# A scored mixture-of-experts layer whose second product is made by token, with the next router's scores as extra weight columns

**Profiler page.** How to read it: one execution, slowest core, us unless ns; L and a number is a source line. 1 busy time by engine, 2 the same in 40 slices (tenths; PEclk the granted TensorE clock), 3 DMA queues, 4 the chain that set the end, 5 groups by cost and what they waited for, 6 DMA issues and landing times.

```text
span 805.4 us, 17899 instructions
## 1 busy us (share of the span) xinstructions
PE 670.8 (83%) x6792; PEld 628.7 (78%) x6792; DVE 655.9 (81%) x1241; ACT 480.0 (60%) x673; POOL 214.4 (27%) x183
## 2 busy tenths in 40 slices
PE   0525252099999999949999999999999999999997
PEld 0313131088888888839999999999999999999997
DVE  7999999999999999967869657756898696676672
ACT  7698888567766766453666555545644544544541
POOL 3200000011111111004343466632344322233422
PEclk9865655589999999968999999999999999999999
DMA  7221311018933323456766565667655765765640
GB/s 192 70 62 44 89 44 30 0 51 147 174 119 107 117 88 107 147 104 218 247 222 196 203 202 196 225 195 245 211 200 187 253 211 187 238 212 190 239 148 30
DMA packets 78342, 123.77 MB, mean 154 GB/s; under 512 B 12986, under 2 KB 60582, under 8 KB 78096
## 3 DMA queue, kind: packets, MB, share of 16 engines
q1 hardware_dynamic: 71120, 106.43, 43.8%
q0 software_dynamic: 7168, 16.64, 5.8%
HBM read 111.30 MB, written 13.75 MB: 155 GB/s over the span
## 4 chain that ended last, share of the span: by engine, by line
PE 50%; DVE 4%; DMA 1%; issue 1%; ACT 0%; POOL 0%; POOLq 0%; SPq 0%; DVEq 0%
PE banks L1281 22%; PE banks L1343 15%; PE banks L1326 8%; PE banks L1256 2%; PE banks L1266 1%; DMA raw<-w1b 1%; DVE mix_spot L1548 1%; DVE w_lo L899 1%; PE banks L1263 1%; DMA xbuf<-mix_y,to_scatter 0%; PE banks L1248 0%; DVE mix_hT_lo L1647 0%; PE banks L1238 0%; DVE mix_y L1671 0%; DVE mix_entry L1573 0%
## 5 line engine op out<-in xcount | busy, mean ns | idle before, releaser
L1281 PE MATMUL banks<-mix_xT_hi,w_hi 128*128 128x240 f32 x576 | 159.6, 277 | 0.6 <-DVE mix_xT_lo L1656 0.6
L1281 PE MATMUL banks<-mix_xT_lo,w_hi 128*128 128x240 f32 x576 | 158.7, 276 | 0.0
L1281 PE MATMUL banks<-mix_xT_hi,w_lo 128*128 128x240 f32 x576 | 158.1, 274 | 0.0
L1382 ACT ACTIVATE mix_hT_hi<-banks 128x480 fp32r<-128x480 f32 x96 | 54.8, 571 | 111.5 <-PE banks L1281 109.2
L709 PE MATMUL banks<-sq,ident 128*128 128x288 f32 x104 | 48.0, 643 | 81.0 <-ACT sq L626 81.0
L1281 PEld LDWEIGHTS banks<-mix_xT_hi,w_hi 128*128 128x128 f32 x576 | 108.9, 189 | 0.9 <-issue 0.8
L1281 PEld LDWEIGHTS banks<-mix_xT_hi,w_lo 128*128 128x128 f32 x576 | 109.1, 189 | 0.0
L1281 PEld LDWEIGHTS banks<-mix_xT_lo,w_hi 128*128 128x128 f32 x576 | 109.0, 189 | 0.0
L1647 DVE SCALAR_TENSOR_TENSOR mix_hT_lo<-banks,mix_hT_hi 128x480 fp32r<-128x480 f32 x96 | 62.7, 653 | 55.8 <-ACT mix_hT_hi L1382 55.7
L709 PEld LDWEIGHTS banks<-sq,ident 128*128 128x128 f32 x104 | 31.8, 317 | 95.9 <-ACT sq L626 62.0
L1343 PE MATMUL banks<-w_hi,mix_hT_hi 128*128 128x384 f32 (+1 forms) x256 | 89.7, 350 | 1.2 <-DVE mix_hT_lo L1647 1.2
(11 more groups left out here) (236 smaller groups left out, 1696.6 us busy)
## 6 DMA issues: line engine op xcount, KB each, us to landing
raw<-w1b SPq DMA_DIRECT2D x16, 1536.0 KB, 7.7
raw<-w2b SPq DMA_DIRECT2D x16, 1536.0 KB, 6.9
raw<-w1a SPq DMA_DIRECT2D x8, 1536.0 KB, 7.6
raw<-w2a SPq DMA_DIRECT2D x8, 1536.0 KB, 7.8
ring<-a SPq DMA_DIRECT2D x9, 864.0 KB, 5.0
qk<-q SPq DMA_DIRECT2D x48, 96.0 KB, 2.3
qk<-k SPq DMA_DIRECT2D x48, 96.0 KB, 2.3
vt<-v SPq DMA_DIRECT2D x24, 192.0 KB, 2.5
```

The source lines that it names most:

```text
L1281: last = pe.matmul(pU[g % TURNS][:, n * N:(n + 1) * N], w1p[m][:, b, c, f * P:(f + 1) * P], xT[s][:, c, 0:N], start=(c == 0 and (s, m) == ...
L1382: act.activation(hT[0][:, 2 * g:2 * g + 2, 0:N], pU[g % TURNS][:, 0:2 * N].rearrange("p (c t) -> p c t", c=2), ACT.Relu).then_inc(ph.h_hi, 1)
```

**Old kernel.**

| | before |
|---|---|
| median of three runs | 809.02 us (807.45 to 809.70) |
| profiled execution | 807.12 us, span 805.4 us |
| TensorE matmul busy | 670.8 us (83%) |
| VectorE busy | 655.9 us (81%) |
| ScalarE busy | 480.0 us (60%) |
| GpSimd busy | 214.4 us (27%) |
| DMA | 123.77 MB, mean 154 GB/s |

**Task.**

```python
# attention: B=4, H=8, S=768, D=48; x becomes [3072, 384]
for t in range(S):
    new_re = ar * S_re - ai * S_im          # a normalised: scale = min(|a|, 0.999) / (|a| + 1e-6)
    new_im = ar * S_im + ai * S_re
    S_re, S_im = new_re + k[t] (x) v[t], new_im
    y[t] = q[t] @ S_re
# first mixture: E=8 experts, D=384, F=1024; w1 [E, 384, 1024], w2 [E, 1024, 384]
xc = x[x @ w_skip > 0]
e = argmax(xc @ w_gate); gate = softmax(xc @ w_gate)[e]
out[do_compute] = xc + gate * (relu(xc @ w1[e]) @ w2[e])
# second mixture, on the result x of the first, same sizes, its own w1 and w2
logits = (x / |x|) @ (emb / |emb|).T / tau
e = argmax(logits); gate = softmax(logits)[e]
out = gate * (relu(x @ w1[e]) @ w2[e])
```

**Patch.** The second weights of the first mixture get 8 more columns for each expert, w2[e] times the normalised embedding of the second router, so that a product by token with 392 columns gives both the 384 channels and the 8 logits. The first mixture then uses the function of the second for its second layer, and the copy by ScalarE, the turning back and the small products are gone. The extra columns are made during the running product: a transposed copy of the second weights (an additional input, laid out outside the kernel) is loaded expert by expert to an unused part of `A`, TensorE multiplies it with the embedding, ScalarE copies the result, TensorE turns it, ScalarE copies it again, and it is stored to `scoring` in DRAM. Each slot of the first mixture loads its 8 columns beside its second weights.

```diff
+    scoring = nc.dram_tensor("scoring", [E, P, FC, E], F32, kind="Internal").ap()
...
-        wr2 = sbuf(outer, "wr2", [P, KC, E])
...
+        wr2 = sbuf("wr2", [P, KC, QUAD])
+        scores = sbuf("scores", [P, E, FC, E])
...
+        def w2_buffer(e):
+            return A[:, e % 2, PSEG:SEG, :].rearrange("p s t -> p (s t)")
+
+        held = w2_buffer(0)[:, 0:E // QUADS * F]
...
             for g in range(RING, GROUPS):
                 load(g)
+                e = g - RING
+                if e >= 2:
+                    sp.wait_ge(scored, e - 1)
+                sp.dma_start(w2_buffer(e).rearrange("p (c f) -> p c f", c=KC),
+                             w2a_t[e].rearrange("(c p) f -> p c f", p=P)).then_inc(w2_loaded[e % 2], 16)
+            sp.wait_ge(scores_copied, 1)
+            sp.dma_start(scoring.rearrange("e p c k -> p e c k"), scores[:, :, :, :]).then_inc(scoring_stored, 16)
             sp.wait_ge(route_loaded, 32)
             sp.wait_ge(gap_set, 1)
...
-            pool.wait_ge(added[0], starts[2])
+            pool.wait_ge(scores_turned, 1)
             pool.memset(A[LANE1 // 2:LANE1, :, PSEG:SEG, :], 1.0).then_inc(gap_set, 1)
...
                 if EARLY + 2 <= g + 1 < GROUPS:
                     negate(g + 1)
+                if g == GROUPS - 2:
+                    act.wait_ge(scored, E)
+                    for n in range(E // QUADS):
+                        act.copy(held[:, n * F:(n + 1) * F].rearrange("p (h f) -> p h f", h=2),
+                                 banks[:, 3 + 2 * n:5 + 2 * n, :]).then_inc(scores_held, 1)
+                if g == GROUPS - 1:
+                    act.wait_ge(scores_turned, 1)
+                    for n in range(E // QUADS):
+                        last = act.copy(scores[:, n * QUADS:(n + 1) * QUADS].rearrange("p i c k -> p c i k"),
+                                        banks[:, 3 + 2 * n:5 + 2 * n, :].rearrange("p b (c i k) -> p (b c) i k", i=QUADS,
+                                                                                   k=QUAD)[:, :, :, 0:E])
+                    last.then_inc(scores_copied, 1)
             spread_last()
...
+            def score(e):
+                if e == 0:
+                    pe.wait_ge(emb_copied, 1)
+                pe.wait_ge(w2_loaded[e % 2], e // 2 * 16 + 16)
+                rows = slice(e % QUADS * QUAD, (e % QUADS + 1) * QUAD)
+                for half in range(2):
+                    for c in range(KC):
+                        low = c * F + half * F // 2
+                        last = pe.matmul(bank[3 + e // QUADS * 2 + half][rows, 0:F // 2], wr2[:, c, :],
+                                         w2_buffer(e)[:, low:low + F // 2], start=(c == 0), stop=(c == KC - 1))
+                last.then_inc(scored, 1)
+
+            def turn_scores():
+                pe.wait_ge(scores_held, 2)
+                for n in range(E // QUADS * FC):
+                    last = pe.transpose(bank[3 + n // 4][:, n % 4 * P:(n % 4 + 1) * P], held[:, n * P:(n + 1) * P],
+                                        ident[:, :])
+                last.then_inc(scores_turned, 1)
...
             for g in range(EARLY, GROUPS):
+                if g > RING:
+                    score(g - RING - 1)
                 pe.wait_ge(squared, g + 1)
                 if g > EARLY:
                     pe.wait_ge(rooted, g)
...
+            score(E - 1)
+            turn_scores()
...
-                if g == 5:
+                if g == 2:
                     dve.wait_ge(emb_T, 1)
-                    dve.tensor_copy(wr2[:, :, :], bank[7][:, 0:KC * E].rearrange("p (c e) -> p c e", c=KC))
+                    dve.wait_ge(wr2_clear, 1)
+                    dve.tensor_copy(wr2[:, :, 0:E], bank[7][:, 0:KC * E].rearrange("p (c e) -> p c e", c=KC))
                     dve.wait_ge(wr_clear, 1)
                     for hh in range(2):
                         rows = slice(LANE1 * hh, LANE1 * hh + D)
-                        dve.tensor_copy(turner[rows, :, 2 * D + E + 1:],
-                                        bank[5 + hh][rows, 0:G * E].rearrange("p (g e) -> p g e", g=G))
+                        last = dve.tensor_copy(turner[rows, :, 2 * D + E + 1:],
+                                               bank[5 + hh][rows, 0:G * E].rearrange("p (g e) -> p g e", g=G))
+                    last.then_inc(emb_copied, 1)
...
-        self.raw2 = sbuf("raw2", [P, FC, DM])
+        self.raw2 = sbuf("raw2", [P, FC, DM + E])
         self.hi1, self.lo1 = (sbuf(f"w1_{part}", [P, 2, KC, F], F32R) for part in ("hi", "lo"))
-        self.hi2, self.lo2 = (sbuf(f"w2_{part}", [P, 2, FC, DM], F32R) for part in ("hi", "lo"))
+        self.hi2, self.lo2 = (sbuf(f"w2_{part}", [P, 2, FC, DM + E], F32R) for part in ("hi", "lo"))
...
-        sp.dma_start(self.raw2[:, :, :], w2).then_inc(ph.loaded2, 16)
+        sp.dma_start(self.raw2[:, :, 0:w2.shape[2]], w2).then_inc(ph.loaded2, 16)
+        if ph.scored:
+            sp.dma_start(self.raw2[:, :, w2.shape[2]:], ph.scoring[bass.ds(e, 1)].rearrange("e p c k -> p (e c) k")
+                         ).then_inc(ph.loaded2, 16)
...
+    def part2(self, ph, w, half):
+        n = w.shape[1] // 2
+        return w[:, half * n:(half + 1) * n, 0:ph.width]
...
     def hi_part2(self, act, slot, half):
-        act.wait_ge(slot.ph.loaded2, slot.j * 16 + 16)
-        act.copy(self.part(self.hi2[:, slot.b], half), self.part(self.raw2[:, :, :], half)
-                 ).then_inc(slot.ph.hi2_ready, 1)
+        ph = slot.ph
+        act.wait_ge(ph.loaded2, (slot.j * 16 + 16) * (2 if ph.scored else 1))
+        act.copy(self.part2(ph, self.hi2[:, slot.b], half), self.part2(ph, self.raw2[:, :, :], half)
+                 ).then_inc(ph.hi2_ready, 1)
...
+        self.width = weights[1].shape[2] + (E if self.scored else 0)
...
-            def turn_y(slot, s):
-                ph = slot.ph
-                pe.wait_ge(ph.yT_ready, slot.j * 2 + 2)
-                for c in range(KC):
-                    last = pe.transpose(turns[s][:, c * P:(c + 1) * P], yT[:, c, s * P:(s + 1) * P], ident[:, :])
-                if ph.scored:
-                    for c in range(KC):
-                        last = pe.matmul(turns[s][:, DM:DM + E], yT[:, c, s * P:(s + 1) * P], wr2[:, c, :],
-                                         start=(c == 0), stop=(c == KC - 1))
-                last.then_inc(ph.y_turned, 1)
...
-                    if before is not None and before.ph.scored and g < SUB:
-                        turn_y(before, g)
                 if (ph.n, slot.at) in ((0, 3), (1, 3)):
                     rank_tokens(phases[ph.n + 1])
                 if (ph.n, slot.at) in ((1, 0), (1, 5)):
                     pe.wait_ge(weighed, 2 if slot.at == 0 else 3)
                 pe.wait_ge(ph.lo2_ready, slot.j * 2 + 2)
-                if ph.scored:
-                    by_channel(slot, before, nxt)
-                else:
-                    by_token(slot, before, nxt)
+                by_token(slot, before, nxt)
...
-            def by_channel(slot, before, nxt):
-                ph, N, b = slot.ph, slot.ph.CAP, slot.b
-                for f in range(FC):
-                    wait_hidden(slot, f)
-                    for c in range(KC):
-                        for s, m in PASSES:
-                            last = pe.matmul(turned(c)[:, 0:N], w2p[m][:, b, f, c * P:(c + 1) * P], hT[s][:, f, 0:N],
-                                             start=(f == 0 and c % 2 == 0 and (s, m) == PASSES[0]),
-                                             stop=(f == FC - 1 and (s, m) == PASSES[-1]), skip_group_check=True)
-                        if f == FC - 1 and c in (1, KC - 1):
-                            last.then_inc(ph.y_made, 1)
-                    if f in (2, 4) and nxt is not None:
-                        turn_next(before, nxt, f // 2 - 1)
-                    list_part(ph, slot, f)
-
             def by_token(slot, before, nxt):
                 ph, b = slot.ph, slot.b
                 for half, m in enumerate(ph.sizes):
-                    pe.wait_ge(before.ph.y_ready, before.j * SUB + (half + 1))
+                    if before is not None:
+                        pe.wait_ge(before.ph.y_ready, before.j * SUB + (half + 1))
                     for f in range(FC):
                         if half == 0:
                             wait_hidden(slot, f)
                         for s, w in PASSES:
-                            last = pe.matmul(pD[0:m, half, 0:DM], hT[s][:, f, half * P:half * P + m], w2p[w][:, b, f, :],
+                            last = pe.matmul(pD[0:m, half, 0:ph.width], hT[s][:, f, half * P:half * P + m],
+                                             w2p[w][:, b, f, 0:ph.width],
                                              start=(f == 0 and (s, w) == PASSES[0]),
                                              stop=(f == FC - 1 and (s, w) == PASSES[-1]))
...
-            def keep_y(slot):
-                ph, N = slot.ph, slot.ph.CAP
```

(69 more changed lines are left out.)

**Effect.** Change in run time: -0.45%.

The changed kernel takes 804.9 us (median of nine runs, 802.81 to 805.77) against 808.17 us for the one before (nine runs, 806.17 to 809.70). The ratio is 0.9955, with a 95% interval of 0.9943 to 0.9967: 3.3 us less, faster by 0.45%.

The account below looks back on a forecast made before the run. TensorE was taken to set the first mixture's pace and VectorE to be full in the running product; 809 us less 10.8 gained over eight slots plus 4.5 of price gave 803 us, range 798 to 809.

Parts of the forecast that it names:

- the two sides of the sum: Whole kernel: 10.8 us gained over the first mixture's eight slots, against 4.5 us lost, mainly in the running product.
- The gain of a slot: First mixture, paced by TensorE: a slot should fall from 18.82 to 17.5 us, 1.35 us less.
- The sum over the slots: First mixture: 1.35 us less in each of eight slots, 10.8 us in all.
- The price: Making the extra columns in the running product, with the fill at its end, should cost 4.5 us in all.
- Late sums: Running product: TensorE's sums may come late to ScalarE; no separate size, part of the 4.5 us.
- The late fill: End of the running product: GpSimd's fill in `A`, at least 5.21 us, waits for turned scores, may end behind the last group.
- The third named cause: Running product: queue loads of 7.8 and 5.0 us fill 12.8 of 13.5 us a group; ring's loads may come late.
- TensorE was said to get nearly full: Running product: an expert's scores add 9.2 us to TensorE's 5.2 us in a group of 13.5 us.
- The way to slower: Running product: late sums or loads hold VectorE 2 us in each of eight groups, giving 817 us; slower had chance 0.11.

**Why the prediction was right, and which of its terms was too large.**

The forecast was 803 us, 798 to 809, with 0.77 for faster; measured were 804.9 us against 808.17, a ratio of 0.9955 (0.9943 to 0.9967). The direction and the two sides of the sum were right, but the fall was 3.3 us where about 6 were forecast. The kernel is faster because TensorE sets the pace of the first mixture, and a plain slot there fell from 18.82 to 17.28 us when the turning back and the small products left it. It is faster by only 3.3 us because making the extra columns costs 4.5 us, most of it in the running product.

- **The gain of a slot was right, even a little low.** It was said that a slot of the first mixture would fall from 18.82 to 17.5 us. It fell to 17.28 us: the hidden half lost 2.01 us with the turning and the small products, and the second layer by token with 392 columns took 0.47 us more than by channel.
- **The sum over the slots was too large; this is the term that missed.** Eight times 1.35 us, 10.8 us, was forecast. With the columns made and not used the kernel took 812.74 us, so their use is worth 812.74 - 804.9 = 7.8 us. Not every slot gained. Six did, 9.2 us together. The first has no result ahead of it to turn back, and its second layer took 0.45 us more. The slot in which VectorE makes the spots of the second mixture's lists took 19.79 us against 19.82 before. The turning of the eighth slot's result stood behind the mixture's last slot, where 1.3 us were gained. That makes 10.1 us in the trace. Against the kernel that makes the columns and does not use them this stretch gave 10.2 us, but the whole span only 8.2: the attention began 0.9 us later with the same running product, and 1.0 us went behind the mixture, 0.6 of it in a load of weights queued behind the routing table.
- **The slot with the spots gained nothing for a reason that the prediction did not have.** VectorE's 3.55 us of spots stand ahead of the third and fourth low parts of the hidden values. Before, the third was done about 2.5 us before TensorE needed it. Without the turning TensorE is there 2.0 us sooner, and by token it needs that part 2.8 us after the hidden half, where by channel it needed it after 5.0. With the spots moved behind the low parts, and the list products that need the spots moved with them, the slot took 18.26 us, 1.55 us less: the spots held it up. How much of the wait comes from the lost turning and how much from the new order, no run separates.
- **The price was right in size, which is partly luck, and partly right in cause.** It was put at 4.5 us without being worked out from its causes; made and not used, the columns cost 812.74 - 808.21 = 4.5 us; in that trace the attention began 3.6 us later than before the change. Two causes of the three named are there. Late sums: between 30 and 165 us VectorE waited 1.9 us for ScalarE in the kernel before and 4.5 in the changed one (3.4 to 4.6 in the five traces with the changed kernel's order), since the first expert's product stood ahead of the sums of squares and waited for the embedding; VectorE came 2.05 us late to its last copy. With the sums ahead of the product those waits were gone, the attention began 4.55 us sooner and the kernel took 800.14 us. The late fill: GpSimd's fill of the borrowed part of `A`, 5.21 us long, waited for the turned scores and ended last, at 164.84 us, and VectorE's copy took 2.91 us instead of 0.40. With the fill in two halves, of which only one waits for the turned scores, the copy took 0.42 us, the attention began 2.0 us sooner and the kernel took 801.33 us. With both edits the attention began 7.1 us sooner, 2.5 us sooner than before the change, and the kernel took 798.18 us.
- **The third named cause is not there.** The queue was said to be nearly full, with loads of 7.8 and 5.0 us in 13.5 us. The ring's loads still landed in 5.1 us (5.0 before), ScalarE waited 2.1 us for them in both kernels, and with TensorE's sums ahead of the products VectorE no longer waited for ScalarE at all, with the same loads in the queue.
- **TensorE was said to get nearly full, and did not.** By the forecast's own terms it would have been over full: 5.2 us of sums and 9.2 of an expert's products in a group of 13.5. Measured were 29.48 us busy of 40. The 9.2 us went by the pace of the kernel before, at a granted clock of 0.59. Six of the eight experts' products took 5.34 to 5.36 us, the first 7.42 and the last 6.27, and the granted clock was 0.87 with them.
- **The way to slower**, 2 us lost in each of eight groups, did not come: the new waits fell into two groups, and from 100 to 140 us VectorE was busy for 40.00 of 40 us, as before.

What stays open: TensorE waited 0.4 to 1.0 us for the first gather in every kernel with the new running product and not in the trace of the one before, also where the mixture was the old one; and the load of weights behind the routing table took 9.2 to 10.4 us in all of them, against 8.66. No run isolates either. The first slot's 72 hidden products were slow in three traces (9.99, 9.17 and 8.87 us) and not in the four others with the new running product (8.30 to 8.40 us), one of which ran the same program up to that slot. In the slowest the granted clock was 0.50 from 374.87 to 376.87 us, and in the quick ones it was 1.00 throughout; what decides it isn't known. The times of one program differ with the clock too, by as much as some of the effects here: of ten runs of the changed kernel, the five with a mean granted clock of 0.953 took 802.80 to 805.56 us, and the five with 0.946 to 0.949 took 805.70 to 808.08 us.

**What to carry to other kernels.**

Work moved to an idle engine is not free by its busy time: ask which small result of that engine the pacing engine awaits, and put the new work behind it, as the sums ahead of the products let the next stage begin 4.55 us sooner here, more than the whole change gave. Look also for what has to wait for the moved work at the end of the stage, above all a fill of a buffer that it borrowed. And where work leaves the pacing engine or changes its order, look for the results of other engines that it will now need sooner: the slot with the spots gained nothing until they were moved.

**What the runs showed of the hardware.**

- **A fill on GpSimd held a copy on VectorE until about its end.** The copy from SBUF to SBUF (288 float32 a partition) took 2.91 us beside the fill, from 162.09 us on, where the fill ended at 164.84; 2.86 us in the kernel with the sums first, which has the late fill too; and 0.40 to 0.42 us without it or at its very end. VectorE's products and sums of two SBUF operands ran beside the same fill at their usual 298 and 224 ns. The Trainium skill, page SBUF — State Buffer, section Who interferes with whom, states that a copy can enter a mode which needs the port pair shared with GpSimd and then blocks for the whole of the other's instruction, and that an operation with two SBUF inputs contends only with GpSimd's reads. By that rule both of these follow, as the fill reads nothing; the traces agree.
- **More work made TensorE's old work faster.** TensorE's sums of squares after 8 us of idle time took 5.61 us, at a granted clock of 0.56. The same sums after an expert's product and 2.77 us of idle time took 3.18 us, at 1.00, in the kernel with the sums first, though 6.13 us, at 0.50, in the changed kernel after a product and the same idle time; so one product ahead does not always bring it. Over 100 to 140 us the granted clock was 0.59 before and 0.87 after. The wait of 1.86 us that VectorE had in the kernel before is gone where the sums came early and fast.
